# A linear-attention and two-layer mixture kernel on one Trainium2 core: the stretch from the attention's end to the first expert's product is rearranged

**Profile.** How to read it: one execution, slowest core, us unless ns; L and a number is a source line. 1 busy time by engine, 2 the same in 40 slices (tenths; PEclk the granted TensorE clock), 3 DMA queues, 4 the chain that set the end, 5 groups by cost and what they waited for, 6 DMA issues and landing times.

```text
span 879.5 us, 17361 instructions
## 1 busy us (share of the span) xinstructions
PE 798.7 (91%) x6272; PEld 765.5 (87%) x6272; DVE 607.4 (69%) x1104; ACT 352.5 (40%) x765; POOL 267.7 (30%) x310
## 2 busy tenths in 40 slices
PE   5999999210899999999999999999999999999996
PEld 4999999200899999999999999999999999999995
DVE  7999997588667766766875677667668756873210
ACT  3777777111323523342343234224423443353332
POOL 3443443061003411430343034114402430252133
PEclk9999999655899999999999999999999999999998
DMA  7566662223202300220131013002201210130000
GB/s 286 194 216 215 214 213 97 71 96 102 69 1 72 99 27 32 73 92 0 48 98 51 0 60 110 27 8 83 97 9 48 91 58 0 48 122 28 1 1 28
DMA packets 22406, 70.01 MB, mean 80 GB/s; under 512 B 3040, under 2 KB 9312, under 8 KB 22368
## 3 DMA queue, kind: packets, MB, share of 16 engines
q1 hardware_dynamic: 19296, 60.06, 19.8%
q0 software_dynamic: 3072, 9.44, 3.3%
HBM read 60.05 MB, written 9.44 MB: 79 GB/s over the span
## 4 chain that ended last, share of the span: by engine, by line
issue 45%; POOL 16%; PE 14%; DVE 5%; POOLq 1%; ACT 0%; DVEq 0%; ACTq 0%
PE ps L925 13%; POOL act_lo L581 11%; POOL out L593 2%; POOL rows L565 2%; DVE at_q L683 2%; DVE cuts L680 1%; POOL this_ids L576 1%; DVE at_q L772 0%; POOLq L580 0%; POOLq L560 0%; PE ps L888 0%; POOLq L589 0%; POOLq L562 0%; POOLq L591 0%; DVE low L697 0%
## 5 line engine op out<-in xcount | busy, mean ns | idle before, releaser
L581 POOL TENSOR_TENSOR act_lo<-gate,act_hi 128x384 fp32r<-128x384 f32 x128 | 130.3, 1021 | 405.3 <-ACT act_hi L639 405.1
L634 ACT ACTIVATE gate<-ps,three 128x384 f32<-128x384 f32 x128 | 74.3, 581 | 237.3 <-PE ps L925 227.9
L925 PE MATMUL ps<-yT_hi,w_in_hi 128*128 128x384 f32 x384 | 132.8, 346 | 1.7 <-DVE yT_lo L842 1.7
L925 PE MATMUL ps<-w_out_hi,act_hi 128*128 128x384 f32 x384 | 130.2, 339 | 2.2 <-POOL act_lo L581 1.9
L925 PE MATMUL ps<-yT_lo,w_in_hi 128*128 128x384 f32 x384 | 130.0, 339 | 0.0
L925 PE MATMUL ps<-yT_hi,w_in_lo 128*128 128x384 f32 x384 | 129.7, 338 | 0.0
L925 PE MATMUL ps<-w_out_hi,act_lo 128*128 128x384 f32 x384 | 128.9, 336 | 0.0
L847 DVE SCALAR_TENSOR_TENSOR gate<-gate,ps 128x384 f32<-128x384 f32 x128 | 70.7, 552 | 83.9 <-ACT gate L634 80.5
L925 PE MATMUL ps<-w_out_lo,act_hi 128*128 128x384 f32 x384 | 128.6, 335 | 0.0
L830 DVE SCALAR_TENSOR_TENSOR act_lo<-ps,act_hi 128x384 fp32r<-128x384 f32 x64 | 35.5, 555 | 77.6 <-ACT act_hi L622 77.6
L622 ACT ACTIVATE act_hi<-ps 128x384 fp32r<-128x384 f32 x64 | 31.5, 492 | 140.8 <-PE ps L925 138.2
(11 more groups left out here) (159 smaller groups left out, 1594.7 us busy)
## 6 DMA issues: line engine op xcount, KB each, us to landing
raw<-in_w SPq DMA_DIRECT2D x48, 512.0 KB, 3.3
attn_wrk<-in_wrk SPq DMA_DIRECT2D x24, 770.5 KB, 4.8
attn_v<-in_v SPq DMA_DIRECT2D x24, 192.0 KB, 4.5
...
raw<-in_w_in SPq DMA_DIRECT2D x6, 512.0 KB, 5.8
raw<-in_w_out SPq DMA_DIRECT2D x6, 512.0 KB, 3.7
rows<-x_rows,gather_ids POOLq DMA_INDIRECT x24
out<-rows,scatter_ids POOLq DMA_INDIRECT x24
```

The costliest lines, as they stand in the source:

```text
L581: pool.tensor_tensor(act[1][:, (H1 + g) % 3, :], gate[:, g % 2, :], act[0][:, (H1 + g) % 3, :].bitcast(F32), ALU.subtract).then_inc(g_lo, 1)
L634: act_.activation(gate[:, g % 2, :], mid[g % 2], ACT.Relu, bias=three[:, 0:1]).then_inc(gate_relu, 1)
L925: last = pe.matmul(out_, w, d, start=start and n == 0, stop=stop and n == len(passes) - 1)
```

**Starting point.**

| | us |
|---|---|
| median of 3 runs | 880.4 (880.32 to 881.22) |
| the profiled execution, its own time | 881.2 |
| its span, first to last instruction | 879.5 |
| PE busy | 798.7 (91%) |
| DVE busy | 607.4 (69%) |
| ACT busy | 352.5 (40%) |
| POOL busy | 267.7 (30%) |
| mean granted clock of TensorE | 0.959 |

**Task.**

```python
# 1. attention with a decaying state: B=4, H=8, S=768, D=48
for t in range(S):
    cur = einsum('bhd,bhe->bhde', u[None] * k[:, :, t], v[:, :, t])
    y[:, :, t] = einsum('bhd,bhde->bhe', r[:, :, t], state + cur)
    state = w[:, :, t, :, None] * state + einsum('bhd,bhe->bhde', k[:, :, t], v[:, :, t])
x = y.transpose(0, 2, 1, 3).reshape(3072, 384)
# 2. mixture: E=8 experts, each takes exactly cap=384 tokens
logits = x @ w_gate
for idx in argsort(-logits.flatten()):      # best (token, expert) pairs first
    tok, e = idx // E, idx % E
    if assigned[tok] < 0 and counts[e] < cap:
        assigned[tok] = e; counts[e] += 1
h[assigned == e] = relu(x[assigned == e] @ w1[e]) @ w2[e]      # w1 384x1024, w2 1024x384
# 3. one more layer for every token: w_in 384x2048, w_out 2048x384
h = h @ w_in
out = (h * clip(h + 3, 0, 6) / 6) @ w_out
```

**Patch.** In attention the last chunk (steps 20 to 23) no longer computes a state: the transposes, `ktT`, `dS`, `total` and the decay are left out there on all engines. In the turn behind the last step, PE computes the output of step 23 ahead of the pick of step 22, and ACT copies `xT` ahead of `x`. The pick of step 23 goes to a bank of its own. DVE sums the logits and computes the choices of tiles 0 to 20 ahead of the mask of step 23 (`choose_first`), those of tile 21 behind it, and reads the logits of the last two tiles from PSUM itself. The range of the logits is found by two small PE products (a transpose, and a broadcast by ones) in place of the reduction on POOL, and the first choice, `low` and `steps` are complete when the attention block closes. The logits now lie in the order of steps, and `tile_no` follows it.

The loads and splits of `w_out` are moved behind the first expert's own loads: ACT splits them at i = 5, 6, 7 and g = 2, 4, 6 of the first body, which is written out, and POOL too, the last three behind its `act_lo` of g = 2, 4 and 6. The second expert's first loads wait until all of `w_out` is split. PE waits for pieces of `w_out` one by one. DVE writes the gather's ids itself as int32, and POOL keeps a copy of the ids afterwards.

```diff
+        last_x_ps = bank(2, PICK)
...
-        LAST = (B - 2) * CHUNKS + CHUNKS - 1
...
-                if old := stage(2):
+                if (old := stage(2)) and old[2] < CHUNKS - 1:
...
+            def choose(tiles):
+                shape = [128, tiles.stop - tiles.start, E]
+                link(dve.tensor_reduce(value[:, tiles], logits[:, tiles, :], AX.X, ALU.max))
+                link(dve.tensor_tensor(open_logits[:, tiles, :], logits[:, tiles, :],
+                                       value[:, tiles].unsqueeze(2).to_broadcast(shape), ALU.is_equal))
+                link(dve.tensor_tensor(open_logits[:, tiles, :], open_logits[:, tiles, :],
+                                       tables.rank[:, :].unsqueeze(1).to_broadcast(shape), ALU.mult))
+                link(dve.tensor_reduce(first[:, tiles], open_logits[:, tiles, :], AX.X, ALU.max))
+                link(dve.tensor_tensor(choice[:, tiles, :], open_logits[:, tiles, :],
+                                       first[:, tiles].unsqueeze(2).to_broadcast(shape), ALU.is_equal))
+
+            def choose_copied(tiles):
+                dve.wait_ge(x_copied, tiles.stop)
+                link(dve.tensor_reduce(logits[:, tiles, :], logit_parts[:, tiles, :, :].rearrange("p t a e -> p t e a"),
+                                       AX.X, ALU.add))
+                choose(tiles)
+
+            def choose_first():
+                choose_copied(slice(0, STEPS - 3))
+                before = logits[:, 0:STEPS - 3, :].rearrange("p t e -> p (t e)")
+                link(dve.tensor_reduce(ends[:, 0:1], before, AX.X, ALU.max))
+                link(dve.tensor_reduce(ends[:, 1:2], before, AX.X, ALU.min))
+                link(dve.tensor_scalar(ends[:, 1:2], ends[:, 1:2], -1.0, None, ALU.mult))
...
                 if prev := stage(1):
                     n, b, c = prev
+                    if n == STEPS - 1:
+                        choose_first()
                     dve.wait_ge(scores_ready, n + 1)
...
-                if old := stage(2):
+                if (old := stage(2)) and old[2] < CHUNKS - 1:
...
-            for tiles, steps in ((slice(0, LAST), STEPS - 2), (slice(LAST, TILES), STEPS)):
-                dve.wait_ge(x_copied, steps)
-                dve.tensor_reduce(logits[:, tiles, :], logit_parts[:, tiles, :, :].rearrange("p t a e -> p t e a"),
-                                  AX.X, ALU.add)
+            choose_copied(slice(STEPS - 3, SUMMED))
+            for n in range(SUMMED, STEPS):
+                dve.wait_ge(x_ready, n + 1)
+                dve.tensor_reduce(logits[:, n, :], (last_x_ps if n == STEPS - 1 else x_ps)[:, :, 2 * D:PICK].rearrange("p a e -> p e a"),
+                                  AX.X, ALU.add).then_inc(last_read, 1)
+                dve.wait_ge(last_read, n - SUMMED + 1)
+                if n < STEPS - 1:
+                    choose(slice(n, n + 1))
+            last = logits[:, STEPS - 3:STEPS, :].rearrange("p t e -> p (t e)")
+            link(dve.tensor_scalar(minus_last[:, :], last, -1.0, None, ALU.mult))
+            link(dve.tensor_reduce(ends[:, 2:3], last, AX.X, ALU.max))
+            link(dve.tensor_reduce(ends[:, 3:4], minus_last[:, :], AX.X, ALU.max))
+            dve.tensor_tensor(ends[:, 0:2], ends[:, 0:2], ends[:, 2:4], ALU.max).then_inc(ends_ready, 1)
+            choose(slice(STEPS - 1, STEPS))
+            dve.wait_ge(ends_turned, 1)
+            link(dve.tensor_reduce(turned_most[:, :], ends_turned_ps, AX.X, ALU.max))
+            dve.tensor_scalar(most[:, :], ident[0:2, 0:2], turned_most[:, 0:1], None, ALU.mult).then_inc(most_ready, 1)
+            dve.wait_ge(most_shared, 1)
+            link(dve.tensor_copy(ends_sb[:, :], ends_all))
+            link(dve.scalar_tensor_tensor(span[:, :], ends_sb[:, :], -1.0, ends_sb[:, :], ALU.mult, ALU.max))
+            link(dve.scalar_tensor_tensor(span[:, :], span[:, :], 2.0 ** -12, ends_sb[:, :], ALU.mult, ALU.add))
+            link(dve.tensor_scalar(tables.low[:, 0:1], span[:, 1:2], -1.0, None, ALU.mult))
+            link(dve.tensor_scalar(span[:, 0:1], span[:, 0:1], span[:, 1:2], 1e-30, ALU.add, ALU.add))
+            link(dve.tensor_scalar(tables.steps[:, :], tables.shares[:, :], span[:, 0:1], None, ALU.mult))
...
+                    if c < CHUNKS - 1:
+                        act.wait_ge(ktT_ready, n + 1)
+                        wait(act, dS_ready, n - 1)
+                        act.activation(ktT[:, b % 2], ktT_ps, ACT.Copy).then_inc(ktT_copied, 1)
...
+                if (prev := stage(1)) and not now:
+                    copy_xT(*prev)
...
+                    source = last_x_ps if n == STEPS - 1 else x_ps
+                    if n >= SUMMED:
+                        act.wait_ge(last_read, n - SUMMED + 1)
+                    copy = act.activation(x[:, b].rearrange("p (a h) e -> p a (h e)", h=2), source[:, :, 0:2 * D], ACT.Copy)
+                    if n < SUMMED:
+                        copy = act.activation(logit_parts[:, n, :, :], x_ps[:, :, 2 * D:PICK], ACT.Copy)
+                    copy.then_inc(x_copied, 1)
+                if prev and now:
+                    copy_xT(*prev)
...
+            def pick(n, bo, now):
+                target = last_x_ps if n == STEPS - 1 else x_ps
+                pe.wait_ge(xT_ready, n + 1)
+
+                pe.wait_ge(own_copied, n + 3 if now else STEPS)
+                if n < STEPS - 1:
+                    wait(pe, x_copied, n)
+                for a in range(PAIRS):
+                    last = pe.matmul(target[:, a, :], xT[:, bo % 2, a, :], pick_gate[:, a, :], start=True, stop=True)
+                last.then_inc(x_ready, 1)
...
+                if old and (now or not prev):
+                    pick(old[0], old[1], now)
...
+                    if c < CHUNKS - 1:
+                        pe.wait_ge(ktT_copied, n + 1)
+                        wait(pe, total_ready, n)
+                        for a in range(PAIRS):
...
+                if old and prev and not now:
+                    pick(old[0], old[1], now)
             pipelined(2, step)
+            pe.wait_ge(ends_ready, 1)
+            pe.matmul(ends_turned_ps, ends[:, 0:2], ident[:, :], start=True, stop=True).then_inc(ends_turned, 1)
+            pe.wait_ge(most_ready, 1)
+            pe.matmul(ends_all, ones2[:, :], most[:, :], start=True, stop=True).then_inc(most_shared, 1)
...
-SLOT_TURNS = (3 * FIRST // 4, FIRST // 4)
+SLOT_TURNS = (FIRST // 2, 0)
+OUT_AT_H, OUT_AT_G = (5, 6, 7), (2, 4, 6)
...
-            for i in range(FIRST // 2):
-                load = FIRST // 2 + i
-                if i >= 2:
-                    sp.wait_ge(weights.split_lo, load - 1)
-                sp.dma_start(weights.raw[:, i % 2, :], io["w_out"][:, i * PART:i * PART + PART]).then_inc(weights.loaded[i % 2], 16)
...
-                    if isinstance(e, int) and i < 2:
-                        sp.wait_ge(weights.split_lo, FIRST)
-                    else:
+                    if i < 2:
+                        sp.wait_ge(weights.split_lo, FIRST // 2 if isinstance(e, int) else FIRST)
+                    if not isinstance(e, int) or i >= 2:
                         sp.wait_ge(expert_lo, 2 * LOADS * e + 2 * LOADS + i - 1)
                     source = io["w1"] if i < LOADS else io["w2"]
                     sp.dma_start(weights.raw[:, i % 2, :], source[i % LOADS][which]).then_inc(weights.loaded[i % 2], 16)
             load_expert(-1)
+            for i in range(FIRST // 2):
+                if i < 2:
+                    sp.wait_ge(expert_lo, 2 * LOADS - 1 + i)
+                else:
+                    sp.wait_ge(weights.split_lo, FIRST // 2 + i - 1)
+                sp.dma_start(weights.raw[:, i % 2, :], io["w_out"][:, i * PART:i * PART + PART]).then_inc(weights.loaded[i % 2], 16)
             with sp.Fori(0, E - 1) as e:
                 load_expert(e)
...
-            pool.wait_ge(ends_ready, 1)
-            pool.partition_all_reduce(ends_all[:, :], ends[:, :], 128, bass.bass_isa.ReduceOp.max).then_inc(ends_shared, 1)
-            for i in range(FIRST // 2):
-                weights.lo(pool, flat_out, slice(i * PART, i * PART + PART), i % 2, FIRST // 2 + i)
-
-            def take_ids(e):
-
-                pool.wait_ge(ids_ready, e + 2)
+            def keep_ids():
 
                 pool.tensor_tensor(next_ids[:, :], new_ids[:, :], zeros[:, :], ALU.add)
                 pool.drain()
-                pool.tensor_copy(gather_ids[:, :], next_ids[:, :])
-                pool.drain()
+
+            def take_ids(e):
+
+                pool.wait_ge(ids_ready, e + 2)
+                if not isinstance(e, int) or e >= 0:
+                    keep_ids()
...
-
-            def body(e, more):
+            keep_ids()
+
+            def split_out(i):
+                cols = slice(i * PART, i * PART + PART)
+                pool.wait_ge(out_hi, i + 1)
+                pool.tensor_tensor(flat_out[1][:, cols], weights.raw[:, i % 2, :], flat_out[0][:, cols].bitcast(F32),
```

(36 more changed lines are left out.)

107 lines of the change are left out of this document (57 added, 50 removed).

**Estimate beforehand.** PE was taken to bound the kernel, except in a routing hole of some 66 us set by DVE's chain. From 879.5 of span, less 20.3 gained, plus 7.0 lost, plus 1.7 and 0.8, came 867.1 us, range 860.5 to 874.

**Effect.** Faster: a run takes 1.1% less time than it did.

The changed kernel takes 870.8 us (median of 4 runs, 869.4 to 871.3) against 880.5 (4 runs, 880.3 to 881.2): a ratio of 0.989, with a 95% interval from 0.987 to 0.990. The forecast was 867.1, in a range of 860.5 to 874. The profiled execution took 869.4 us, its span 867.7, at a mean granted clock of 0.968.

A forecast was written before the change was run, and what follows sets the result against it.

The forecast's parts named there:

- Term 1: Attention's end, up to the first cut of routing: 8.7 us gained (7.4 to 9.0).
- leaving out `dS` gives 0.62 us for each: Attention's steps 20 and 21: each gets 0.62 us shorter without `dS`, while leaving out the transposes gives nothing.
- the pick that moves: Attention's end: the pick of step 22 moves behind the output of step 23, bringing the last pick 1.09 us earlier.
- Term 2: Routing rounds: without POOL's `w_out` splits, three slow rounds take 3.68 us each, 10.1 us gained (9.9 to 10.1).
- Term 3: The ids ahead of the gather: DVE writes them, POOL's operations and drains go, 1.5 us gained.
- Term 4: First expert, which takes over the `w_out` splits: 7.0 us lost (1 to 10).
- The first stall: First expert, g = 7: POOL's work holds DVE's `assign` and L847, and PE waits; 2.7 us lost.
- collisions of `name` and `name_q`: First expert: these DVE operations meet POOL's `act_lo` of g = 5 and 6 and the last split; 2.0 us lost.
- the first expert absorbs the splits: Rival for the first expert: only 1 to 2.5 us lost, 861.7 us in all; chance 0.20.
- the second rival: First expert: stalls at their upper bounds and one clock fall costing 1.8 us, 871.9 us in all; chance 0.13.
- The clock did not stay low: Rival for the first expert's remaining steps: the clock stays at 1.2 GHz, 882.6 us in all; chance 0.04.
- another cause of the slow rounds: Rival for routing: something else, such as loads, slows the rounds, no gain there, 877.2 us in all; chance 0.05.

The follow-up runs named there:

- e1: Changed kernel with POOL's split of `w_out` at g = 4 replaced by three writes of constants of about the same length; 869.4 us.
- e7: Kernel before the change with only the `w_out` loads and splits moved into the first expert; 877.4 us.
- e5: The changed kernel run again without an edit; 871.2 us.
- e6: Changed kernel with the `w_out` loads and splits put back ahead of the first expert; 872.2 us.
- e2: Changed kernel with the second expert's loads each waiting only for the split that frees its own slot; 868.4 us.
- e9: Changed kernel with 9 idle products on PE ahead of its wait at g = 7 of the first body; 869.7 us.

**Why the prediction was right, and where its steps were not.**

**Term 1: 8.7 forecast, 7.6 measured, and that only by luck at the start.** The last pick came at 157.19, where I had put it at 157.1. Luck and an error cancelled there. The turn of step 20 starts at 129.08 instead of 130.17, 1.1 us earlier, before the change does anything. That lead is there at PE's third turn (21.39 us against 22.49) and stays. The other runs have the turn of step 20 anywhere from 128.74 (e1) to 130.09 (e7), and e5, the same kernel, has it at 129.97. Counted from that turn to the first cut, it is 40.03 us before (170.20 - 130.17) and 33.49 after (162.57 - 129.08), in e5 33.49 as well: a gain of 6.5. From that turn to the end of the last pick it is 29.25 us before and 28.11 after, a gain of 1.14 and not 2.33. The step "leaving out `dS` gives 0.62 us for each" fails first. A turn falls from 5.98 (148.11 - 142.13) to 5.68 (146.58 - 140.90), by 0.30: `dS` took only 0.55 from its start to the next one's (147.56 to 148.11), the values' part ahead of it now takes 0.10 more to the next start, and from the own terms to the pick it is 1.52 instead of 1.39, PE now waiting 0.47 for the copy. The turn of step 20 has lost its transposes but keeps a `dS`, and is longer than before, at 6.13. Together that is 0.44 and not 1.24. I had read that the copy ended 0.12 us ahead of the pick and taken the missing transposes for free; they cost 0.13 a turn. And the pick that moves gives 0.7, not 1.09: PE now waits 0.79 for `xT` in its place, which the pick had covered. Behind the pick the way to the cut is 5.38 us and not 4.4. The second small product takes 0.67 from DVE to DVE (160.09 to 160.76) and not 0.3, above my upper bound of 0.6; the block's end 0.56 and not 0.34; DVE reaches the last sum 0.43 behind the pick and not 0.1; the small operations are 0.12 longer.

**Term 2: exact.** 10.1, by e6 and e7 the work on `w_out`, and by the rows of e6 POOL's splits. e7 adds that the same move also took 2 us off the reduction on POOL, which my sum had in term 1 without knowing its cause.

**Term 3: 1.35 of 1.5.** I had priced the drain in the 0.91 ahead of the gather at 0.36. Without it 0.94 stay between DVE's last write and the gather. They include the handoff from DVE to POOL, which took 0.17 in the kernel before (214.34 to 214.51), so an estimate puts the drain at 0.91 less 0.77, 0.14; no run takes it out alone. The gather was not held up by DVE's split to its end, as a row had led me to fear: it starts at 197.61, inside DVE's split that runs from 196.58 to 197.79. That agrees with the rule that I had cited from the Trainium skill ("SBUF — State Buffer", Who interferes with whom).

**Term 4: 7.0 forecast, 7.5 measured.** The first stall is right in place, cause and size (2.57 for 2.7; e1). The second is the load's, as forecast (e2), and its 2.63 lies near the 2.3; but my working gave only 0.8, and the 2.3 was a choice. What failed is the cut into separate terms. I had 2.0 for collisions of `name` and `name_q` and 2.3 for the load; measured are a wait of 0.25, a clock loss of 1.7 and a wait of 2.63. These 4.6 us are one chain of 16.4 to 16.7 us against some 12.1 of PE's work (16.65 less the three), and inside it waits and slow products can be exchanged: at full clock (e9) the same stretch has waits of 0.69, 0.72 and 2.52. The rest of the body's loss (7.5 - 2.57 - 4.6 = 0.3) is not assigned. I also had the last split end too early: it starts 56.9 us behind the first product (262.90 - 205.97) and not 52.6 (277.7 - 225.08), in part as I had not carried the first stall on to it, and it takes 3.90 us instead of 2.34, held by DVE.

**The rivals.** That the first expert absorbs the splits is refuted (body 7.5 longer). The clock did fall once, as in the second rival, and a granted clock below 1.00 in the first body stood on my own list of what would show the forecast wrong. But its 1.8 us did not come on top; they hid in the chain (e9). The Trainium skill ("TensorE: Matmul & The Clock Gate", Why this matters for your kernels) warns that a gap drops the clock; the trace agrees behind the first wait (2.57 us, then 0.50), though not behind the second (2.63 us, then 1.00). The 871.9 that I had worked out beside it lies near the measured median for another reason, term 1. The clock did not stay low. The rows of e6 speak against another cause of the slow rounds.

So the side was right, and the size to 3.7 us, 13.3 forecast and 9.7 measured; the median lies at the upper edge of the 863 to 871 for which I had given my forecast. Term 1 is the one that was mis-sized. Of the 3.7 us by which the forecast lies below the median, 2.2 are attention's end (1.2 up to the last pick, 1.0 behind it), 0.15 the ids and 0.5 the first body. The remaining 0.9 is not assigned; it is no more than what the 4 runs spread (869.4 to 871.3).
